# Expert weights in two parts: how many of the eight low pieces GpSimd makes and how many VectorE makes

### What is the reference?

```python
for e in range(E):                      # E = 8, D = 512, F = 1024
    mask = e_idx == e
    h = np.maximum(xc[mask] @ w1[e], 0.0)
    y[mask] = gate_w[mask, None] * (h @ w2[e])
out[do_compute] = xc + y
```

### What was edited?

GpSimd makes the low parts of pieces 0 to 3 and VectorE those of 4 to 7, for the experts 2 to 7. The counts that others wait for, and the loads of pieces 4 and 5, follow the constant.

```diff
         hi_a = count("w_hi_a")
         hi_v = count("w_hi_v")
-        LG = 6
+        LG = 4
         LV = NR - LG
         lo_g = count("w_lo_g", 2 * LG)
         lo_v = count("w_lo_v", 2 * LV)
```

### What does the profiler show before the change?

The page is one execution under the profiler, slowest core; times in us unless marked ns, Lnnn a source line. Parts: engine busy times, 40 slices in busy tenths (PEclk is TensorE's granted clock), DMA queues, the critical chain, the costliest instruction groups (busy, mean ns, idle before and its releaser), DMA issues. The chain is left out here.

```text
span 1592.0 us, 22696 instructions
## 1 busy us (share of the span) xinstructions
PE 1379.4 (87%) x6856; PEld 1172.2 (74%) x6857; DVE 847.2 (53%) x1978; ACT 471.2 (30%) x850; POOL 336.9 (21%) x243
## 2 busy tenths in 40 slices
PE   4777875799999999999999999997065999999697
PEld 3555652689889898988989889896044777777575
DVE  5678773556464554746546465564944422223542
ACT  2554553222222222222222222222322222223231
POOL 2566656000000000000000000001517400000840
PEclk9887786799999999999999999999577999999799
DMA  6998974401102010120201202001546111114520
GB/s 125 231 223 221 234 204 138 161 1 61 61 19 69 0 60 12 47 70 4 76 21 59 71 0 89 20 20 65 196 174 221 34 40 40 45 42 142 186 75 21
DMA packets 113154, 142.50 MB, mean 90 GB/s; under 512 B 43826, under 2 KB 76594, under 8 KB 113104
## 3 DMA queue, kind: packets, MB, share of 16 engines
q1 hardware_dynamic: 90336, 110.94, 24.0%
q10 hardware_dynamic: 17408, 18.88, 3.6%
q0 software_dynamic: 5360, 12.19, 2.0%
HBM read 99.33 MB, written 48.36 MB: 93 GB/s over the span
## 5 line engine op out<-in xcount | busy, mean ns | idle before, releaser
L774 PE MATMUL p_h<-x,w_in_hi 128*128 128x384 f32 x1536 | 395.5, 339 | 11.8 <-DMA x<-xT_lo 10.0
L785 PE MATMUL p_y<-w_out_hi,g 128*128 128x512 f32 x1152 | 388.3, 395 | 0.0
L774 PEld LDWEIGHTS p_h<-x,w_in_hi 128*128 128x128 f32 x1536 | 282.5, 190 | 28.4 <-issue 10.9
L774 PE MATMUL p_h<-x,w_in_lo 128*128 128x384 f32 x768 | 260.5, 339 | 0.0
L785 PEld LDWEIGHTS p_y<-w_out_hi,g 128*128 128x128 f32 x1152 | 216.2, 188 | 43.2
L605 DVE CUSTOM_DVE_ANT_0 product<-rows,w_score 128x512 f32<-128x512 f32 x351 | 240.1, 735 | 6.7 <-PEq L689 6.7
L861 DVE TENSOR_TENSOR g_full<-p_h,g_full 128x384 f32<-128x384 f32 x192 | 107.0, 557 | 236.2 <-ACT g_full L815 235.9
L785 PE MATMUL p_y<-w_out_lo,g 128*128 128x512 f32 x576 | 226.7, 394 | 0.0
L815 ACT ACTIVATE g_full<-p_h 128x384 f32<-128x384 f32 x192 | 94.4, 492 | 407.8 <-PE p_h L774 407.8
L672 POOL DMA_INDIRECT lists<-rows,place_i x39 | 39.8, 1021 | 781.1 <-DVE place_i L658 773.2
L1149 PE MATMUL pe_h<-w_in_hi,exT 128*128 128x512 f32 x448 | 155.2, 418 | 21.5 <-issue 11.5
(11 more groups left out here) (122 smaller groups left out, 1503.5 us busy)
## 6 DMA issues: line engine op xcount, KB each, us to landing
raw<-in_moe_w SPq DMA_DIRECT2D x64, 512.0 KB, 4.6
v_raw<-in_v SPq DMA_DIRECT2D x16, 576.0 KB
xT_hi<-x_hi ACTq DMA_DIRECT2D x32, 288.0 KB, 4.9
xT_lo<-x_lo ACTq DMA_DIRECT2D x32, 288.0 KB, 5.4
x<-xT_hi SPq DMA_DIRECT2D x12, 768.0 KB, 6.3
x<-xT_lo SPq DMA_DIRECT2D x12, 768.0 KB, 8.1
out<-rows SPq DMA_DIRECT2D x12, 768.0 KB, 4.3
k_raw<-in_k SPq DMA_DIRECT2D x15, 576.0 KB
```

Source lines behind the costliest of these rows:

```text
L774: last = nc.tensor.matmul(p_h[f % 2][:, 0:BT], W["in"][pw][:, ch, f * P:(f + 1) * P], x[r][px][:, ch, :], start=i == 0, stop=i == DC * 3 - 1)
L785: last = nc.tensor.matmul(p_y[:, j, :], g[f % NG][pg][:, j * P:(j + 1) * P], W["out"][pw][:, f, :], start=f == 0 and i == 0, stop=f == FC ...
```

### How long did it take before?

| | |
|---|---|
| median of 3 runs | 1596.14 us (1594.96 to 1596.44) |
| profiled execution, span | 1592.0 us |
| PE busy | 1379.4 us (87%) |
| DVE busy | 847.2 us (53%) |
| ACT busy | 471.2 us (30%) |
| POOL busy | 336.9 us (21%) |
| GpSimd waiting for a finished result at L1277, from 1000 us on | 291.9 us in 24 waits |
| TensorE waiting for VectorE's hT at L1159 | 18.4 us in 3 waits |
| TensorE waiting for a low part at L1149 | 8.5 us in 2 waits |

### Did it help?

Run time went up by 1.2%.

The change makes the kernel slower: 1615.37 us median (1614.78 to 1616.18, 4 runs) against 1596.29 us (1594.96 to 1599.27, 4 runs), a ratio of 1.0117 with a 95% interval of 1.0101 to 1.0133, so +19 us. The forecast was 1610 us, 1601 to 1619. The profiled execution after has a span of 1614.5 us.

What follows compares the result with a forecast made beforehand. TensorE sets the pace inside long experts and at boundaries waits for GpSimd's last low piece or VectorE's hT. Six splits' 0, 0.5, 5.5, 3, 0 and 5.5 us add 14.5 to 1596.14: 1610 us, 1601 to 1619 in 8 of 10 cases.

Steps and rivals of the forecast that it cites:

- What is won: TensorE's waits for GpSimd at two boundaries, 5.61 and 2.87 us: at most 3.5 and 1 us to be won.
- What is lost ahead of hT: Two more VectorE pieces ahead of the next tile's row copy and hT, colliding with GpSimd's, delay TensorE's second product.
- the fourth split: TensorE's second product starts 4 us later there; after the 1 us won, some 3 us remain.
- the forecast 14.5 us of delay: Sum over the six splits: 0, 0.5, 5.5, 3, 0 and 5.5 us, added to 1596.14 us.
- the first split: Net 0 there: 4 us lost, 3.5 us won.
- the second and fifth: Splits put at +0.5 and 0 us; at the fifth, earlier loads and a GpSimd that ends sooner offset the pieces.
- The other side: Extra VectorE pieces at 1.2 us vanish in its slack, waits and load come forward: 1591 us; faster by over 0.2%: 0.07.

### Why the direction was right and 5 us of the size were missing

**The main cause.** At six expert boundaries (splits) VectorE and GpSimd make the eight low parts of the weights of a later expert, pieces of 128x1024 numbers; the change moved two of GpSimd's six to VectorE. The two engines make them at the same time, and in this kernel they do not run side by side: a VectorE piece takes 1.2 us alone and up to 3.4 us beside a GpSimd piece, and GpSimd's median piece went from 2.58 to 3.24 us. At four of the six splits VectorE's two pieces had taken 2.3 us, ahead of most of GpSimd's work; its four pieces now take 9.0 us, as they reach into it. The small row copy behind them takes 2.6 us in place of 0.4 as well, but at five of six splits it did so before. All this stands ahead of VectorE's hT, the low part of the hidden values, which TensorE needs for the second product of an expert's first tile. TensorE's waits for hT in the expert stage rose from 18.2 us (2 waits) to 33.1 us (6), and the kernel from 1596.3 to 1615.4 us. With VectorE's two additional pieces left out it took 1592.9 us; with GpSimd's pieces left out 1569.0; with all eight on VectorE 1591.9; with the same pieces made one engine after the other 1601.1. With two of VectorE's four moved behind hT it took 1598.2. So it is not the number of pieces on VectorE, but that they overlap GpSimd's, and that they do so ahead of hT.

The Trainium skill, SBUF — State Buffer, section "SBUF: two separate sides", calls the port pair that both engines share an exclusive lock, held for the whole instruction, and counts VectorE operations with two SBUF inputs and 2-port modes among those that need it. The traces agree: piece and copy each lengthen by 2.1 to 2.2 us, a little less than a GpSimd piece takes alone (2.4 us), and the low parts of hT and xT, whose first input is in PSUM, keep their 0.68 us.

**What is won.** Before, TensorE waited for a GpSimd piece at two boundaries, 5.61 and 2.87 us; the forecast gave at most 3.5 and 1 us for them, the rest being the loop boundary. Both waits went, and boundaries of 2.64 and 2.08 us stayed: 3.0 and 0.8 us won. Right.

**What is lost ahead of hT.** The forecast gave the additional pieces the 3.4 us of a collided one and added them to the way to hT. Right in mechanism: at the fourth split it put the copy's end 14.8 us behind the start of the last result of the tile before, measured 14.7 (1479.34 to 1494.0), and TensorE's second product 4 us later in the tile, measured 4.1 (13.0 against 8.9 us).

**The step that failed: the time of TensorE behind its waits was left out of the sum.** The forecast counted only the delay until hT and gave the matmuls behind it no longer time than before. From TensorE's start on the second expert to its start on the last the stretch grew by 18.8 us: 11.2 us of idle time and 7.5 us in which TensorE was busy longer with the same matmuls. Behind a wait of 5.9 us, with the granted clock at 0.70 in it, the 24 matmuls of the second product ran at 0.79 and kept TensorE busy for 7.3 us, against 5.85 us at 1.00, the 2.4 GHz level, where no wait stood ahead of them. The fourth split shows the step alone: the forecast left 3 us there (4 lost, 1 won), and 4.1 lost and 0.8 won are 3.3; the other 2.7 of the measured 6.0 us are these matmuls, 8.55 us in place of 5.85. That the total still came within 5 us is in part luck: of the forecast 14.5 us of delay 11.2 were measured as idle time, 3.3 too many, while 7.5 us of busy time were left out.

**Single boundaries.** The forecast had 0 for the first split (4 lost and 3.5 won, rounded down) and +0.5 and 0 for the second and fifth; measured were +4.7, -1.7 and -5.3 us. At the first, TensorE waited 5.9 us for hT where the forecast had 4 lost, and the slower matmuls came on top. GpSimd began 2.0 us earlier in the tile than before (2.5 us behind TensorE's first matmul, before 4.5), as the store ahead of it landed 2.3 us after its issue, before 4.3. At the second and fifth, VectorE's high parts had waited for weight loads, which came only once GpSimd's fifth and sixth piece had freed their buffers. VectorE at the second split before, then at the fifth after:

```profile
1204.45 0.69 DVE L1211 CAST w_out_hi<-raw 128x1024 fp32r<-128x1024 f32 x1 [5.42 <-DMA raw<-in_moe_w]
```

```profile
1504.33 2.68 DVE L1211 CAST w_out_hi<-raw 128x1024 fp32r<-128x1024 f32 x4
```

After the change the four high parts at the fifth split ran in 2.68 us with no wait, and TensorE's wait for hT fell from 9.56 to 6.09 us there and from 8.59 to 7.12 us at the second. The forecast named this gain and priced it too low, and priced the loss at the first split too low.

**The other side.** The forecast's way to a faster kernel, 1591 us, needed the additional pieces at 1.2 us each. With GpSimd's pieces left out, four pieces do vanish in VectorE's slack; the condition, that GpSimd starts late enough, did not hold, as GpSimd started 0.6 to 2 us behind VectorE's first low piece at every split.

What stays open: how much of the 27 us between the kernel before (1595.7) and the one without GpSimd's pieces (1569.0) is collision, that of the row copies included, and how much is raw buffers freed late; no run parts the two.

### What carries over to other kernels?

Of the kernels here that make all eight low parts, the one that gives none to GpSimd was the fastest: 1591.9 us, against about 1596 with six of them on GpSimd, 1601.1 with four on each engine one after the other, and 1615.4 with four on each at once. VectorE made eight pieces and a copy alone in 9.4 us, sooner than four and a copy beside GpSimd in 11.4 us. So before sharing elementwise work between these two engines, time it on VectorE alone. VectorE's operations with one input in PSUM (hT, xT) lost nothing beside GpSimd. Price a move to an engine by the duration that its rows show beside the neighbour that it will have, and follow it to the next thing that engine owes TensorE. Where a new wait of TensorE is forecast, add the matmuls behind it at the clock that rows behind such waits show.

### What did the runs show of the hardware that was not expected?

- A long overlap costs both engines, not only the one that came second: in one stretch of the changed kernel VectorE made four pieces in 11.15 us (2.8 each) and GpSimd four in 12.77 us (3.2 each); one after the other they took 4.6 and 9.4 us.
- A wait that keeps GpSimd idle for 5.3 to 13.6 us at the first three splits made the changed kernel about 12 us faster (ratio to the kernel before 1.0043 in place of 1.0117), although the wait was put in ahead of work on which TensorE and the loads depend.
- The one-input high part of VectorE (128x1024, SBUF to SBUF) collides too: in the kernel with two pieces moved behind hT three took 8.39 us beside GpSimd, 0.7 us each alone.
